# Attention half: ScalarE's small operands and the odd group's exponential ahead of tanh and casts

### Which function is being tuned?

```python
def _attn_ref(q, k, v, i_gate, f_gate, o_gate):      # B, H, S, D = 2, 8, 768, 40
    ...
    for t in range(S):
        kt, vt, qt = (k[:, :, t], v[:, :, t], q[:, :, t])
        m_new = np.maximum(f_gate[:, :, t] + m, i_gate[:, :, t])
        f_stab = np.exp(f_gate[:, :, t] + m - m_new)
        i_stab = np.exp(i_gate[:, :, t] - m_new)
        m = m_new
        C = f_stab[:, :, None, None] * C + i_stab[:, :, None, None] * np.einsum('bhd,bhe->bhde', vt, kt)
        n = f_stab[:, :, None] * n + i_stab[:, :, None] * kt
        h_tilde = np.einsum('bhde,bhe->bhd', C, qt)
        denom = np.maximum(np.abs(np.einsum('bhd,bhd->bh', n, qt)[:, :, None]), 1.0)
        o = 1.0 / (1.0 + np.exp(-o_gate[:, :, t]))
        y[:, :, t] = o * h_tilde / denom

def reference(...):
    x = _moe_ref(attention, w_tok1, w_tok2, w_ch1, w_ch2)   # relu(x^T w_tok1) w_tok2, then relu(u w_ch1) w_ch2
    return _moe2_ref(x, w_ch1, w_ch2)                       # real part of a 2D FFT, norm, MLP
```

### What was edited?

For the chunks of the first half, ScalarE runs, behind the even group's exponential and the decay, the spreading of the left operand `L` for the next chunk and then the odd group's exponential; tanh of the gate, the cast of x and the weight casts follow in the odd group's turn. GpSimd's low part of x moves to the odd group as well, behind the scaling of the state, and the weight pieces 0 to 7 go in pairs to the odd groups 3, 5, 7 and 9, on both engines (`SPLIT_AT` serves both).

```diff
-SPLIT_AT = {2: (0,), 3: (1,), 4: (2,), 5: (3,), 6: (4,), 7: (5,), 8: (6,), 9: (7,), 11: (8,), 12: (9,), 13: (10,),
+SPLIT_AT = {3: (0, 1), 5: (2, 3), 7: (4, 5), 9: (6, 7), 11: (8,), 12: (9,), 13: (10,),
             14: (11, 12, 13), 15: (14,), 16: (15,), 17: (16, 17), 18: (18,)}
...
-            def attend(n):
-                cc, g = n // 2, n % 2
+            def weigh(n):
                 act.wait_ge(logw_done, n + 1)
                 if n >= 2:
                     act.wait_ge(s_done, n - 1)
...
+            def attend(n):
+                cc, g = n // 2, n % 2
+                if n < 2 or g == 0 or n > NG // 2:
+                    weigh(n)
                 if g == 0 and 1 <= cc < NC:
                     decay(cc)
+                    if n == 6:
+                        sources_hi(2)
+                    if n < 10:
+                        spread(cc + 1)
+                    weigh(n + 1)
+                    if n == 10:
+                        spread(cc + 1)
...
                 if n == 1:
                     gates_hi(1)
-                if n == 2:
                     sources_hi(1)
...
-                if n == 6:
-                    sources_hi(2)
...
-                if g == 0 and cc >= 1:
+                if g == 1 and 1 <= cc < NC or g == 0 and cc >= NC:
                     gate(cc)
-                    if cc + 1 < NCC:
-                        spread(cc + 1)
-                if g == 0 and 2 <= cc <= NC:
+                if g == 0 and NC <= cc < NCC - 1:
+                    spread(cc + 1)
+                if g == 1 and 2 <= cc < NC or g == 0 and cc == NC:
                     result_hi(cc - 2)
...
```

### What does the profiler show before the change?

One profiled execution on the slowest core, in us unless ns is written; L12 is line 12 of the kernel. 1 busy time (PEld: TensorE's weight loads), 2 busy tenths in 40 slices (PEclk: granted clock), 3 DMA queues, 4 the chain that ended last, 5 costly groups with the idle time before them and its releaser, 6 DMA issues.

```text
span 367.0 us, 6131 instructions
## 1 busy us (share of the span) xinstructions
PE 358.5 (98%) x2339; PEld 347.4 (95%) x2339; DVE 194.4 (53%) x423; ACT 152.4 (42%) x323; POOL 129.2 (35%) x128
## 2 busy tenths in 40 slices
PE   8899999999999999999999999999999999999996
PEld 3788898999999999999999999999999999999996
DVE  7878764555343352144951686447934784431321
ACT  4678798889573232011341244505305302320310
POOL 6248878988988000010035300734414100000000
PEclk9999999999999999999999999999999999999999
DMA  7968999862434000003032100614051101001001
GB/s 155 249 178 227 239 297 280 208 192 55 147 99 138 20 0 0 20 28 121 1 109 71 56 0 8 226 54 162 2 161 38 36 2 54 0 20 36 1 18 38
DMA packets 18753, 34.36 MB, mean 94 GB/s; under 512 B 2637, under 2 KB 7893, under 8 KB 18725
## 3 DMA queue, kind: packets, MB, share of 16 engines
q1 hardware_dynamic: 17652, 32.40, 31.4%
q0 software_dynamic: 352, 1.31, 1.3%
q10 hardware_dynamic: 720, 0.27, 0.3%
HBM read 29.35 MB, written 4.62 MB: 93 GB/s over the span
## 4 chain that ended last, share of the span: by engine, by line
PE 90%; DVE 4%; ACT 3%; issue 2%; DMA 1%; ACTq 0%; DVEq 0%
PE ps L722 32%; PE ps L699 25%; PE ps L582 5%; PE ps L702 4%; PE ps L701 4%; PE ps L658 3%; PE ps L831 3%; PE ps L636 3%; PE ps L558 2%; PE ps L675 2%; PE ps L567 2%; PE ps L592 2%; PE ps L807 1%; PE ps L538 1%; PE ps L555 1%
## 5 line engine op out<-in xcount | busy, mean ns | idle before, releaser
L1015 ACT ACTIVATE h_hi<-ps 128x384 fp32r<-128x384 f32 x88 | 43.2, 491 | 117.9 <-PE ps L702 117.8
L1262 DVE SCALAR_TENSOR_TENSOR h_lo<-ps,h_hi 128x384 fp32r<-128x384 f32 x88 | 48.8, 555 | 54.5 <-ACT h_hi L1015 54.1
L1268 DVE TENSOR_TENSOR xt<-ps,xt 128x320 f32<-128x320 f32 x24 | 11.8, 490 | 65.6 <-PE ps L722 65.6
L722 PE MATMUL ps<-ch_hi,h_hi 128*128 128x320 f32 x144 | 45.1, 313 | 0.0
L722 PE MATMUL ps<-ch_hi,h_lo 128*128 128x320 f32 x144 | 44.5, 309 | 0.0
L722 PE MATMUL ps<-ch_lo,h_hi 128*128 128x320 f32 x144 | 44.5, 309 | 0.0
L722 PE MATMUL ps<-m_hi,h_hi 128*128 128x320 f32 x120 | 37.3, 311 | 0.0
L722 PE MATMUL ps<-m_hi,h_lo 128*128 128x320 f32 x120 | 37.1, 309 | 0.0
L722 PE MATMUL ps<-m_lo,h_hi 128*128 128x320 f32 x120 | 37.1, 309 | 0.0
L699 PE MATMUL ps<-uT_hi,ch_hi 128*128 128x384 f32 x96 | 32.5, 338 | 0.3 <-DVE xt L1444 0.3
L699 PE MATMUL ps<-uT_lo,ch_hi 128*128 128x384 f32 x96 | 32.1, 335 | 0.0
(11 more groups left out here) (165 smaller groups left out, 867.8 us busy)
## 6 DMA issues: line engine op xcount, KB each, us to landing
ch_raw<-in_ch SPq DMA_DIRECT2D x11, 384.0 KB, 6.2
vk<-in_vk SPq DMA_DIRECT2D x12, 328.0 KB, 4.9
raw<-in_kq SPq DMA_DIRECT2D x16, 240.0 KB, 3.6
m_raw<-in_m SPq DMA_DIRECT2D x11, 320.0 KB, 4.5
kq<-in_kq SPq DMA_DIRECT2D x16, 192.0 KB, 5.5
og<-in_o SPq DMA_DIRECT2D x12, 160.0 KB, 5.2
x_scratch<-xt SPq DMA_DIRECT2D x12, 160.0 KB, 2.2
out<-xt SPq DMA_DIRECT2D x12, 160.0 KB, 1.8
```

The source lines that it names most:

```text
L722: mm = pe.matmul(bank, h[hx][:, f, i * P:(i + 1) * P], w[wx][:, f], start=(f == 0 and hx == 0 and wx == 0), stop=(f == FCH[k] - 1 and hx = ...
L1015: act.activation(h[0][:, f], h_bank(k, f), ACT.Relu).then_inc(hhi_done, 1)
L1262: dve.scalar_tensor_tensor(out=h[1][:, f], in0=h_bank(k, f), scalar=0.0, in1=f32(h[0][:, f]), op0=ALU.max, op1=ALU.subtract).then_inc(hlo_ ...
L1268: dve.tensor_tensor(xt[:, tile], o_bank(n), xt[:, tile], ALU.add).then_inc(o_done, 1)
```

### What were the times without the change?

| | before |
|---|---|
| median of 3 runs | 369.07 us |
| the profiled execution | 368.92 us, span 367.0 us |
| TensorE matmul (PE) busy | 358.5 us, 98% of the span |
| VectorE (DVE) busy | 194.4 us, 53% |
| ScalarE (ACT) busy | 152.4 us, 42% |
| GpSimd (POOL) busy | 129.2 us, 35% |
| 30 to 40 us: PE, DVE, ACT, POOL busy | 9.29, 8.18, 9.72, 7.27 us |
| 40 to 50 us: PE, DVE, ACT, POOL busy | 9.81, 6.47, 7.96, 9.53 us |

### What was expected?

The prediction took TensorE as the limit, nearly always busy from 20 to 56 us. Losses of 0.7, 0.9 and 0.5 summed to about +2.1 us, giving 371.1 us, with 368.9 to 372.7 in 8 of 10 cases.

### Did it help?

Change in run time: +0.39%.

The changed kernel took 370.14 us (median, 370.07 to 370.34) against 368.6 us for the kernel before on the same chip. The ratio is 1.0039, 95% interval 1.0026 to 1.0052: slower by about 1.44 us (1.54 between the medians). The forecast was 371.1 us, range 368.9 to 372.7, slower with a chance of 0.66.

A forecast was written before the change was run, and what follows sets the result against it.

The forecast's parts named there:

- The one chain that was worked out to the end: GpSimd from the state's decay to the weighted keys, ending at 43.88; log-weight matmul at about 45.2, not 44.34: 0.9 us lost.
- the pause one chunk earlier: TensorE's pause on ScalarE before the log-weight matmul at 37.49, 0.49 us before, would grow: 0.5 to 0.9 us lost.
- little would come back: On TensorE, said to be full after the delays, so little of the lost time would be regained; no size given.
- scaled q of the last chunk: GpSimd's scaling of q for the last chunk, also behind two weight parts, would cost perhaps 0.5 us more.
- ScalarE's gain: ScalarE's new order could win about TensorE's 0.49 us pause at most, though the odd exponential passes about 1.4 us of work.
- The rival of the prediction: GpSimd keeps up as its operations come free earlier, and the pauses on ScalarE go: 368.3 us; chance of faster 0.18.

### Why was the prediction right, and where its sum was off?

**The main cause: GpSimd's list, not ScalarE's.** The prediction said that the kernel would lose because the low part of x and two weight parts were put behind the scaling of the state, which waits for TensorE, so that the next even group's keys and with them the next even exponential come late. That is what was measured. With GpSimd's list alone changed and ScalarE left in the old order the kernel took 370.3 us, ratio 1.0045; with GpSimd's list put back and ScalarE's new order kept it took 368.9 us, ratio 1.0006. The changed kernel took 370.14 us, ratio 1.0039.

**The one chain that was worked out to the end came out, its last digit by luck.** Behind the scaling of the state in chunk 3 (a chunk is 128 tokens, in an even and an odd group of heads) the prediction put the low part (0.87), two weight parts (2.00) and the keys (0.47), and had the keys end at 43.88; they ended at 43.90. The chain began 0.14 us later than placed (40.68 against 40.54) and was 0.12 shorter than its sum (3.22 against 3.34); these two nearly cancel. It had the log weights of group 11 start at about 45.2 instead of 44.34; they started at 45.30. Such a sum can be had from a trace because an engine that works off its list in order adds plain durations: the keys of group 8 had their weights at 36.98 and their load at 37.87, and waited in the list until 43.43. The Trainium skill says in Perfetto Trace Analysis, in the part on the per-engine timelines, that ScalarE, VectorE and GpSimd are strict FIFO; this trace agrees, with these 5.56 us of keys that were ready and not begun.

**The term that was mis-sized is the pause one chunk earlier.** The prediction added 0.7 us (0.5 to 0.9) because the pause before the log weights of group 9 would grow. It shrank, from 0.49 to 0.24 us, and these log weights and the state matmuls of chunk 3 behind them started only 0.18 us later (37.67 against 37.49, 38.87 against 38.69). The even exponential ahead of them came at 36.38 instead of 36.23. In the kernel before it had not waited for its keys but for ScalarE's own list, three copies of gate rows and a weight cast, so the late keys had that time to hide in. First the end of that list in the kernel before, then the keys in the kernel after:

```profile
34.93 0.84 ACT L972 ACTIVATE AB<-g_bh 8x768 fp32r<-8x768 f32 x1
...
35.80 0.52 ACT L880 ACTIVATE tok_hi<-tok_raw 128x384 fp32r<-128x384 f32 x1
...
36.23 0.58 ACT L948 ACTIVATE W<-ps 128x512 f32<-128x512 f32 x1
```

```profile
35.81 0.46 POOL L1570 TENSOR_TENSOR kw<-vk,W 128x160 f32<-128x160 f32 x1
```

**Two terms were missing, and that they nearly cancel is luck.** The token mix on TensorE waits for the same low part of x that was moved, 0.38 us in each chunk; the prediction did not count it. In chunk 3 the wait for the late keys outlasts it, but in chunk 4 it is a loss of its own, with 0.08 that the state matmuls there lost besides: 0.46 us. And the prediction said that little would come back, while 0.44 us did: before group 12, TensorE had been held in the kernel before (its mask matmul started at 48.77, behind the exponential at 48.05), and a later TensorE no longer meets that wait.

Put beside the prediction's terms, the lag of TensorE in the profile is:

| term | predicted | measured |
|---|---|---|
| pause before group 9 | 0.7 | 0.18 |
| keys of group 8, to the log weights of group 11 | 0.9 | 0.78 |
| token mix and state of chunk 4 | none | 0.46 |
| wait before group 12 that is no longer met | little | -0.44 |
| scaled q of the last chunk | 0.5 | 0.38 |
| sum | 2.1 | 1.36 |

The time grew by 1.44 us. The forecast of 371.1 us also started from 369.07 us, the median of 3 runs; that of 6 was 368.6.

**ScalarE's gain was rightly put near zero.** The odd exponentials did move ahead, from 39.84 to 38.87 and from 48.05 to 46.39. TensorE even had the log weights of one early group 0.82 us sooner (19.27 against 20.09), but gave it back at the score matmul of the group after, which waits for VectorE. This is that matmul in the timeline of the kernel after, with those log weights ahead of it:

```profile
19.27 0.39 PE L538 MATMUL ps<-R,L 128*128 128x512 f32 x1
...
23.08 1.13 PE L558 MATMUL ps<-kq 128*128 128x256 f32 x4 [0.97 <-DVE S L1229]
```

In the kernel before it started at 23.16 after a wait of 0.23 us. The gain of 0.82 us became 0.08. With ScalarE's new order and GpSimd's old list the log weights of group 13 came 0.17 us earlier than in the kernel before, and in the one execution profiled a load of gates that landed late took more than that afterwards. The rival of the prediction, that GpSimd keeps up and the kernel reaches 368.3 us, did not come: GpSimd's pieces came free no earlier than placed (the low part at 40.68 against 40.54).

**Either of GpSimd's two moves alone costs less than both.** With the weight parts single again the kernel took 369.08 us (ratio 1.0007, 0.999 to 1.0024); with the low part ahead of the state's scaling and the pairs kept it took 369.38 us (ratio 1.0015, 1.0007 to 1.0024). The chain from the state matmuls to the keys had room for about one of them: it overran by 0.40 us where the token mix is late too and by 0.78 where it is not, and the first change takes 0.98 us out of it, the second 0.86. In the profiled execution with the low part moved ahead, TensorE is level with the kernel before until 53.3 us and loses 1.3 us only then, to a load of gates that landed late (last section); so the 0.55 us that this kernel kept are not shown to be GpSimd's.

### What carries over to other kernels?

When a piece is moved on one engine, follow what moves with it on the others: here the order on ScalarE was worth nothing, and the partner pieces that were carried along on GpSimd cost all of the 1.4 us. Don't put work that others wait for, or long work in pairs, behind an instruction that waits for the bottleneck engine: add up the list from that wait to the next piece someone needs, and compare it with when that piece was needed before. An exponential that is ready earlier is worth something only if the wait that ends last in front of TensorE is that exponential.

### What did the runs show of the hardware that was not expected?

**A load that lands just in time shows as scatter.** From 44 to 56 us the DMA queues are full (mean busy share 1.04 to 1.06 in slices of 4 us in the kernel before). The 160 KB of gates for the next batch's first chunk (`og`) landed 6.0 us after the issue in the kernel before, and 8.8 us after it in the profiled execution with GpSimd's list put back. ScalarE's tanh waits for them, first in the kernel before, then there:

```profile
51.34 0.47 ACT L916 ACTIVATE xe<-og 128x320 f32<-128x320 f32 x1 [0.58 <-DMA og<-in_o]
```

```profile
53.12 0.47 ACT L918 ACTIVATE xe<-og 128x320 f32<-128x320 f32 x1 [2.04 <-DMA og<-in_o]
...
54.24 1.12 PE L584 MATMUL ps<-vk,S 128*128 128x84 f32 x8 [0.71 <-DMA vk<-in_vk]
...
57.04 0.38 PE L638 MATMUL ps<-x_hi,tok_hi 128*128 128x320 f32 x1 [0.78 <-POOL x_lo L1544]
```

TensorE also waits for the values (`vk`), but that wait doesn't set the time. What the tanh loses is passed on whole, through ScalarE's list and GpSimd's low part, to the token mix 3.9 us behind it and to the end of the stage:

| profiled execution | tanh | token mix | last log weights |
|---|---|---|---|
| kernel before, 368.92 us | 51.34 | 55.26 | 70.81 |
| GpSimd's list put back, 370.54 us | 53.12 (+1.78) | 57.04 (+1.78) | 72.58 (+1.77) |
| weight parts single, 369.44 us | 52.02 (+0.68) | 55.95 (+0.69) | 71.48 (+0.67) |
| low part ahead of the scaling, 370.05 us | 52.64 (+1.30) | 56.57 (+1.31) | 72.12 (+1.31) |

These three kernels scatter by 1.3 us and more (368.67 to 370.54, 368.82 to 370.28, 368.74 to 370.05), and so does the kernel before in the same rounds (368.49 to 371.95), though its six executions of the first comparison lie within 0.70 us. In the changed kernel and the one with GpSimd's new list alone the gates landed 5.5 us after the issue and the tanh, at 51.73 and 51.70, did not wait; in six and five executions they scatter by 0.27 and 0.36 us (370.07 to 370.34, 370.19 to 370.55). So the load of the gates sets a floor that a faster first half would meet; that this is the whole reason of the scatter is read from the profiles and was not tried.

**A GpSimd subtraction of 0.86 us took 1.64 beside VectorE.** The low part of x takes 0.86 to 0.89 us nearly everywhere. Moved ahead of the state's scaling it ran twice beside work on gate rows on VectorE, and took 1.33 us at 37.08 and 1.64 at 44.88:

```profile
44.84 0.95 DVE L1307 TENSOR_TENSOR AB<-g_A,g_ah 8x768 fp32r<-8x768 f32 x1
44.88 1.64 POOL L1542 TENSOR_TENSOR x_lo<-xt,x_hi 128x320 fp32r<-128x320 f32 x1
45.82 0.69 DVE L1229 TENSOR_TENSOR S<-ps,W 128x512 f32<-128x512 f32 x1
```

The Trainium skill says in the GPSIMD Engine Reference, under Key points, that GpSimd shares its SBUF interfaces with VectorE and contends with VectorE instructions that have two SBUF inputs. The trace fits that: the first VectorE line has two such inputs, and the subtraction grew by 0.78 us. The kernel before shows it too: its keys took 1.18 us instead of 0.47 beside the same VectorE instruction. In the run above it cost nothing, since GpSimd then waited 0.46 us for TensorE.
